# Routed feed-forward: rows gathered by sorted token numbers, and the first expert's weights split inside the routing stage

## The chip, the cores and the metric

The kernel runs on 1 core of one Trainium2 chip. The metric is the device time of one execution in microseconds (us). PE is the matmul engine (TensorE), DVE is VectorE, ACT is ScalarE, POOL is GpSimd, SP is the queue that issues most transfers. The kernel took 1010.33 us (median of 3 runs, 1007.84 to 1013.25).

## The reference

Three stages follow each other. The first is a delta-rule attention over 4 batches, 8 heads, 768 positions and head size 48. Its output is laid out as 3072 rows (tokens) of 384 numbers. The second stage sends each row to one of 8 experts:

```python
xn = x / (norm(x) + 1e-6); en = expert_emb / (norm(expert_emb) + 1e-6)
logits = xn @ en.T / tau                  # 3072 x 8
expert_idx = argmax(logits)               # one expert for each row
gate_w = softmax(logits)[expert_idx]
for e in range(8):
    mask = expert_idx == e
    out[mask] = gate_w[mask] * (relu(x[mask] @ w1[e]) @ w2[e])   # 384 -> 1024 -> 384
```

The third stage is dense: `elu(x @ w_in) @ w_out`, 384 to 2048 to 384, for all 3072 rows.

## The kernel before, in words

The program is four blocks one after the other: `attention`, `route`, `experts`, `dense`. In each block every engine has its own list of instructions, written out in order. Between two blocks all engines meet: none begins the next block before each has come to the end of its list.

`attention` works on 24 items (6 chunks of 128 positions by 4 batches). ACT's `keep_rows` (line 569) copies the output of item n into `xrows[:, n]`, so at the end 24 tiles of 128 tokens lie in SBUF. A row has 385 places; the last holds the token's number.

`route` (line 781) turns the 24 tiles (PE, line 879), copies them from PSUM (DVE `keep_tile`, line 970), multiplies them by the expert embeddings (PE, line 888) and squares the rows for the norms (ACT, line 930). Then a chain of small DVE instructions, each waiting for the one before it (`link`), makes the one-hot choice, the gate of each token, and, by a matmul with a triangle of ones (lines 917 and 918), the place of each token in the order sorted by expert (`place`, line 1029). At its end `tiles` holds three whole numbers for each expert: the number of its first tail, how many tails it has, and its first column.

`experts` (line 1043) first multiplies each row by its gate (DVE 12 tiles, line 1315; ACT 12, line 1268). POOL scatters the 24 tiles to their sorted places in DRAM (line 1173). Meanwhile the nine pieces of the first expert's weights are loaded into a ring of 3 buffers (SP, line 1156). ACT makes the high float16 half of each (`high`, line 1260) and DVE the low half (`low`, line 1311). Each engine then reads 24 whole numbers from `tiles` into registers (`shares`, line 1132, a `value_load` each). When all scatters have landed, SP loads the sorted rows back (line 1162). PE turns them (line 1186), ACT (line 1275) and DVE (line 1324) split them into two float16 halves `x_t`.

Then comes `group` for each expert: its first 352 columns in 8 steps m. Step m has `hidden(m)` (9 matmuls, line 1202) and, from m = 2 on, `output(m - 2)` (9 matmuls, line 1213). ACT and DVE split the hidden values and, one piece a step, the next expert's weights. What lies beyond 352 columns goes through `tail`, 64 columns at a time, in a loop over registers. `dense` follows, PE-bound to the end.

## Time and profile before

| | |
|---|---|
| median of 3 runs | 1010.33 us |
| profiled execution, its own time | 1009.19 us |
| span of its instructions | 1007.2 us |
| PE busy | 889.9 us (88%) |
| DVE, ACT busy | 564.8, 561.4 us (56% each) |
| POOL busy | 238.7 us (24%) |
| DMA read, written | 67.76 MB, 9.45 MB |

The span is counted from the first to the last instruction of the profiled execution; 1.99 us of its own time lie around the span. In the page's row of 40 slices each digit is the busy share of a slice of 25.2 us in tenths, and PEclk is the granted TensorE clock in tenths of full speed.

### The profile page before, as it was taken

How to read it: one execution, taken by the hardware profiler on the slowest of the kernel's cores; microseconds unless marked ns; L12 is line 12 of the kernel's file. 1: busy time of each engine (PE TensorE's matmuls, PEld its weight loads, DVE VectorE, ACT ScalarE, POOL GpSimd, SP SyncE). 2: the span in 40 equal slices, each digit the busy share in tenths (PEclk: the TensorE clock that was granted, in tenths of full speed). 3: DMA queues.
4: the chain of work that ended last, by engine and by line, in shares of the span. 5: the costliest groups of instructions: out<-in, count | busy, mean ns of one | idle time of the engine just before them, and what ended most of it. 6: DMA issues, size and time to landing. Idle time of an engine off the chain costs nothing. (4 is left out here: it accounts for less than half of the span.)

```text
span 1007.2 us, 27397 instructions
## 1 busy us (share of the span) xinstructions
PE 889.9 (88%) x11523; PEld 604.7 (60%) x11523; DVE 564.8 (56%) x998; ACT 561.4 (56%) x1045; POOL 238.7 (24%) x291
## 2 busy tenths in 40 slices
PE   3799898999979206999999999999999999999997
PEld 3688787888865104666666676555555555555553
DVE  7678787777645635666655632544444444444443
ACT  3677677777735425666666643545454454544543
POOL 5466666656541271000000000001001010010101
PEclk9899999999998657999999999999999999999999
DMA  8144333332100267554554400000000000000000
GB/s 309 55 124 128 114 110 121 111 103 72 42 2 2 90 242 265 158 157 141 154 154 142 136 1 2 1 1 32 1 1 33 1 31 0 0 31 0 32 1 31
DMA packets 38108, 78.80 MB, mean 78 GB/s; under 512 B 3816, under 2 KB 26480, under 8 KB 38000
## 3 DMA queue, kind: packets, MB, share of 16 engines
q1 hardware_dynamic: 34928, 67.77, 21.6%
q0 software_dynamic: 3072, 9.45, 2.5%
q8 instruction: 85, 1.39, 0.6%
q14 instruction: 23, 0.19, 0.1%
HBM read 67.76 MB, written 9.45 MB: 77 GB/s over the span
## 5 line engine op out<-in xcount | busy, mean ns | idle before, releaser
L1411 PE MATMUL bankH<-rows_or_y,wd 128*128 128x512 f16 (+1 forms) x864 | 201.7, 379 | 1.7 <-PEq L1050 1.7
L1423 PE MATMUL bankO<-wd,gd_hi 128*128 128x384 f16 x768 | 187.4, 326 | 1.3 <-DVE gd_lo L1500 0.7
L1411 PEld LDWEIGHTS bankH<-rows_or_y,wd 128*128 128x128 f16 x864 | 84.5, 98 | 93.7 <-issue 1.8
L1423 PE MATMUL bankO<-wd,gd_lo 128*128 128x384 f16 x384 | 125.2, 326 | 0.0
L656 DVE CAST_PREDICATED merge<-pair_mask,bankA 128x512 f16<-128x512 uint16 x120 | 85.2, 710 | 49.4 <-PE bankA L378 48.7
L1423 PEld LDWEIGHTS bankO<-wd,gd_hi 128*128 128x128 f16 x768 | 74.6, 98 | 62.7 <-DVE gd_lo L1500 3.5
L1527 POOL DMA_INDIRECT out<-o_rows,dest x24 | 25.7, 1069 | 343.3 <-ACT o_rows L1477 337.8
L1493 DVE SCALAR_TENSOR_TENSOR gd<-hd_exp,hd 128x512 f32<-128x512 f32 x96 | 66.4, 692 | 66.8 <-ACT hd_exp L1463 66.8
L1500 DVE SCALAR_TENSOR_TENSOR gd_lo<-gd,gd_hi 128x512 f16<-128x512 f32 x96 | 66.4, 692 | 64.4 <-ACT gd_hi L1471 64.4
L1471 ACT ACTIVATE gd_hi<-gd 128x512 f16<-128x512 f32 x96 | 60.4, 630 | 69.0 <-DVE gd L1493 69.0
L1461 ACT ACTIVATE hd<-bankH 128x512 f32<-128x512 f32 x96 | 57.2, 596 | 71.1 <-PE bankH L1411 71.0
L1202 PE MATMUL bankM<-xs_t,we 128*128 x576 | 94.0, 313 | 1.6 <-DVE xs_t L1324 1.6
L1213 PE MATMUL bankM<-h_hi,we 128*128 128x352 f16 x384 | 93.7, 312 | 0.0
L1463 ACT ACTIVATE hd_exp<-hd_neg 128x512 f32<-128x512 f32 x96 | 60.4, 629 | 47.9 <-DVE hd_neg L1490 47.9
L553 ACT CAST x_inv<-bankA 128x512 f16<-128x512 f32 x96 | 56.0, 583 | 47.7 <-PE bankA L389 47.7
L557 ACT CAST y_inv<-bankA 128x512 f16<-128x512 f32 x120 | 70.8, 590 | 13.5 <-PE bankA L400 11.7
L1490 DVE TENSOR_SCALAR hd_neg<-hd 128x512 f32<-128x512 f32 x96 | 40.9, 426 | 66.1 <-ACT hd L1461 66.0
L1202 PEld LDWEIGHTS bankM<-xs_t,we 128*128 128x128 f16 x576 | 55.9, 98 | 30.7 <-issue 1.8
L1311 DVE SCALAR_TENSOR_TENSOR we<-stage,we 128x768 f16<-128x768 f32 (+1 forms) x56 | 60.0, 1074 | 19.9 <-ACT we L1260 19.9
L378 PE MATMUL bankA<-x_inv,bt_hi 128*128 128x64 f16 x960 | 49.8, 195 | 20.9 <-DVE merge L656 14.3
L1516 POOL COPY dest<-perm 128x4 int32<-128x4 int32 (+1 forms) x6 | 1.5, 254 | 252.1 <-SPq L1364 243.5
L1333 DVE TENSOR_TENSOR h_lo<-h,h_hi 128x352 f16<-128x352 f32 x64 | 33.5, 523 | 47.9 <-ACT h L1284 47.9
(199 smaller groups left out, 1631.6 us busy)
## 6 DMA issues: line engine op xcount, KB each, us to landing
kq_t<-in_kq_rows SPq DMA_DIRECT2D x24, 512.0 KB, 4.4
stage<-in_moe_w SPq DMA_DIRECT2D x24, 512.0 KB, 3.7
stage<-in_moe_w SPq DMA_DIRECT2D x32, 384.0 KB, 3.8
k_tok<-in_k_pad SPq DMA_DIRECT2D x24, 384.0 KB, 3.5
rows_or_y<-x_sorted SPq DMA_DIRECT2D x12, 385.0 KB, 7.8
k_norm<-in_k_tok SPq DMA_DIRECT2D x24, 192.0 KB, 2.5
v_in<-in_v_tok SPq DMA_DIRECT2D x24, 192.0 KB, 2.5
stage<-in_moe_w_in SPq DMA_DIRECT2D x8, 384.0 KB, 3.5
```

Of the source, the lines that this page charges most:

```text
L557: nc.scalar.copy(half_cols(y_inv[:, it.b], i, True), as_blocks(y_bank[:, :], i)).then_inc(s_yv[i], 1)
L656: nc.vector.copy_predicated(half_cols(merge[:, i], i, False), pair_mask[:, i, :].rearrange("p (n b) -> p n b", b=2 << i).unsqueeze(1) .to_ ...
L1202: last = nc.tensor.matmul(h_bank[m % 2][:, 0:GROUP], we1[:, par, a, c, P * m:P * m + P], xs[b][:, c, :], start=c == a == b == 0, stop=c == ...
L1213: last = nc.tensor.matmul(y_bank[c][:, 0:GROUP], we2[:, par, a, m, P * c:P * c + P], (h_lo if b else h_hi)[:, m % 4, :], start=m == a == b ...
L1311: nc.vector.scalar_tensor_tensor(out=dst[1], in0=src, scalar=SC, in1=dst[0], op0=ALU.mult, op1=ALU.subtract).then_inc(s_lo, 1)
L1411: last = nc.tensor.matmul(h_bank[f % 4][:, :], wd1[:, a, c, P * f:P * f + P], y_t[:, b, c, bass.ds(blk * NB, NB)], start=c == a == b == 0, ...
L1423: last = nc.tensor.matmul(o_bank[s][:, 0:DM], (g_lo if a else g_hi)[:, f % 4, P * s:P * s + P], wd2[:, b, f, :], start=f == a == b == 0, s ...
L1461: nc.scalar.activation(h[:, f % 4], h_bank[f % 4][:, :], ACT.Copy, scale=1 / SC / SC).then_inc(s_h, 1)
L1463: nc.scalar.activation(h_exp[:, f % 4], h_neg[:, f % 4], ACT.Exp).then_inc(s_exp, 1)
L1471: nc.scalar.activation(g_hi[:, f % 4], g_32[:, f % 4], ACT.Copy, scale=SC).then_inc(s_gh, 1)
L1493: nc.vector.scalar_tensor_tensor(out=g_32[:, f % 4], in0=h_exp[:, f % 4], scalar=-1.0, in1=h[:, f % 4], op0=ALU.add, op1=ALU.max).then_inc ...
L1500: nc.vector.scalar_tensor_tensor(out=g_lo[:, f % 4], in0=g_32[:, f % 4], scalar=SC, in1=g_hi[:, f % 4], op0=ALU.mult, op1=ALU.subtract).th ...
```

## The change

The rows go to DRAM in token order while the attention runs: SP stores each tile as ACT finishes it, so the attention block ends when the last store has landed. The first three weight pieces are loaded behind it. `route` also splits the first expert's nine pieces (ACT and DVE, between their own steps) and computes one thing more: besides a token's place, the token number and the gate that belong to each sorted place. They are moved there by two runs of 24 matmuls with one-hot matrices, which DVE (`at_tile`, `at_lane`) and POOL (`moved`) make. POOL then gathers the sorted tiles from DRAM, 6 inside `route` and 18 inside `experts`, with a ring of 8 semaphores. In `experts` only three tiles are gated, turned and split before the first expert's group begins. The other 21 follow inside its steps, three in each of steps 0 to 6. The numbers in `tiles` are no longer read at the block's start: PE reads them in the 8 steps of the first group (one in step 0, three in each other step), ACT and DVE read three in each expert's group, one in each of steps 2, 3 and 4. The scatter to DRAM, the wait for it and the reload are gone.

```diff
+            def keep_rows(it):
+                sp.wait_ge(s_o, it.n + 1)
+                sp.dma_start(x_rows[P * it.n:P * it.n + P, :], xrows[:, it.n, :]).then_inc(s_kept, 16)
...
+                if it.n == 0:
+                    sp.wait_ge(s_tok, 3)
...
+                if it.n >= 0:
+                    keep_rows(it)
 
             each_item(-SQUARE, body)
+            for j in range(NSLOT):
+                weights.load(sp, 0, j)
+            sp.wait_ge(s_kept, 16 * NT)
...
+            for f in range(2):
+                nc.gpsimd.iota(tok_id[CH * f:CH * f + CH].rearrange("p c b -> p (c b)"),
+                               pattern=[[P, NCH], [CH, 2], [2 * S, 2]], base=S * f, channel_multiplier=1).then_inc(s_tok, 1)
+                pool.wait_ge(s_tok, f + 1)
+            nc.gpsimd.tensor_copy(xrows[:, :, DM], tok_id[:].rearrange("p c b -> p (c b)")).then_inc(s_tok, 1)
...
+    def load(self, sp, e, j):
+
+        need(sp, self.ready, NPC * e + j - NSLOT + 1)
+        src, dst = self.piece(e, j)
+        sp.dma_start(dst, src).then_inc(self.staged[j % NSLOT], 16)
+
...
+def gather_tile(nc, pool, pers, x_rows, s_row, t):
+
+    need(pool, s_row[t % RING], 16 * (t // RING))
+    nc.gpsimd.indirect_dma_start(
+        out=pers["xrows"][:, t, :], out_offset=None,
+        in_=x_rows, in_offset=bass.IndirectOffsetOnAxis(ap=pers["source"][:, t:t + 1], axis=0)).then_inc(s_row[t % RING], 16)
...
             sp.dma_start(tau_in[:], tau.to_broadcast([P, 1])).then_inc(s_tau, 16)
+            for j in range(NSLOT, NPC):
+                weights.load(sp, 0, j)
...
+            def onto_tiles(of):
+                return of.unsqueeze(2).to_broadcast([P, NT, NT])
+
+            pool.wait_ge(s_at, 1)
+            nc.gpsimd.tensor_tensor(moved[:, :, 0], at_tile[:], onto_tiles(number[:]), ALU.mult).then_inc(s_mn, 1)
+            pool.wait_ge(s_g16, 2)
+            for a in range(2):
+                nc.gpsimd.tensor_tensor(moved[:, :, 1 + a], at_tile[:], onto_tiles(gate_16[:, a]),
+                                        ALU.mult).then_inc(s_mn, 1)
+            pool.wait_ge(s_src, 1)
+            for t in range(AHEAD):
+                gather_tile(nc, pool, pers, x_rows, s_row, t)
...
-            onehot = work[:, 4].rearrange("p t e -> p (t e)")
-            nc.tensor.matmul(m_bank[0][:, 0:192], before[:], onehot, start=True, stop=True)
-            nc.tensor.matmul(m_bank[1][:, 0:192], ones[:], onehot, start=True, stop=True).then_inc(s_mp, 1)
+            pe.wait_ge(s_pool, 1)
+            counted = onehot[:].rearrange("p e t -> p (e t)")
+            nc.tensor.matmul(m_bank[0][:, 0:192], ones[:], counted, start=True, stop=True)
+            nc.tensor.matmul(m_bank[1][:, 0:192], less_all[:], counted, start=True, stop=True).then_inc(s_mp, 1)
+
+            pe.wait_ge(s_mn, 1)
+            for t in range(NT):
+                if t % LANES == 0:
+                    pe.wait_ge(s_al, t // LANES + 1)
+                last = nc.tensor.matmul(lt_bank[0][:, 0:NT], at_lane[:, t, :], moved[:, t, 0, :],
+                                        start=t == 0, stop=t == NT - 1)
+            last.then_inc(s_np, 1)
+            pe.wait_ge(s_mn, 3)
+            for t in range(NT):
+                last = nc.tensor.matmul(lt_bank[1][:, 0:2 * NT], at_lane[:, t, :],
+                                        moved[:, t, 1:3, :].rearrange("p a t -> p (a t)"), start=t == 0, stop=t == NT - 1)
+            last.then_inc(s_gp, 1)
...
+                if t >= 4:
+                    act.wait_ge(s_act, t)
+                nc.scalar.activation(sq_junk[:, t % 4], xrows[:, t, 0:DM], ACT.Square, accum_out=ss[:, t:t + 1]).then_inc(s_act, 1)
+                if t in (5, 11, 17):
+                    weights.high(act, 0, t // 6)
...
+            for j in range(NSLOT, NPC):
+                weights.high(act, 0, j)
...
+                if t in (9, 13, 17):
+                    weights.low(dve, 0, t // 4 - 2)
...
+                weights.low(dve, 0, t - 5 * GT + 3)
+            weights.low(dve, 0, 7)
+            weights.low(dve, 0, 8)
...
+            link(nc.vector.tensor_scalar(gate_u[:], mx[:, 2], SC, None, ALU.mult))
+            nc.vector.tensor_copy(gate_16[:, 0], gate_u[:]).then_inc(s_g16, 1)
 
             dve.wait_ge(s_mp, 1)
...
+            link(nc.vector.tensor_tensor_scan(incl[:].rearrange("p e t -> p (e t)"), m_bank[0][:, 0:192],
+                                              zero192[:], 0.0, ALU.add, ALU.add))
+            link(nc.vector.tensor_tensor(work[:, 6].rearrange("p t e -> p (t e)"),
+                                         incl[:].rearrange("p e t -> p (e t)"), m_bank[1][:, 0:192], ALU.add))
+            link(nc.vector.tensor_tensor(work[:, 7].rearrange("p t e -> p (t e)"),
+                                         work[:, 6].rearrange("p t e -> p (t e)"),
+                                         onehot[:].rearrange("p e t -> p (e t)"), ALU.mult))
+            link(nc.vector.tensor_reduce(pos_f[:], work[:, 7].rearrange("p t e -> p (t e)")
+                                         .rearrange("p (e t) -> p t e", e=E_N), axis=AX.X, op=ALU.add))
+            link(nc.vector.tensor_copy(pos_i[:, 0], pos_f[:]))
+            nc.vector.tensor_scalar(pos_i[:, 2], pos_i[:, 0], 7, None, ALU.logical_shift_right).then_inc(s_pi, 1)
+            nc.vector.tensor_scalar(pos_i[:, 1], pos_i[:, 0], P - 1, None, ALU.bitwise_and).then_inc(s_pi, 1)
+            dve.wait_ge(s_pi, 2)
+            nc.vector.tensor_tensor(at_tile[:], lane[:, 0:NT].unsqueeze(1).to_broadcast([P, NT, NT]),
+                                    pos_i[:, 2].unsqueeze(2).to_broadcast([P, NT, NT]), ALU.is_equal).then_inc(s_at, 1)
+            for t in range(0, NT, LANES):
+                nc.vector.tensor_tensor(at_lane[:, t:t + LANES], lane[:].unsqueeze(1).to_broadcast([P, LANES, P]),
+                                        pos_i[:, 1, t:t + LANES].unsqueeze(2).to_broadcast([P, LANES, P]),
+                                        ALU.is_equal).then_inc(s_al, 1)
+            dve.wait_ge(s_g16, 1)
+            nc.vector.tensor_tensor(gate_16[:, 1], gate_u[:], gate_16[:, 0], ALU.subtract).then_inc(s_g16, 1)
+            dve.wait_ge(s_np, 1)
+            nc.vector.tensor_scalar(source[:], lt_bank[0][:, 0:NT], float(MID), None, ALU.add).then_inc(s_src, 1)
+
+            link(nc.vector.memset(start[:], 0.0))
+            dve.wait_ge(s_gp, 1)
+            link(nc.vector.tensor_copy(gate_u[:], lt_bank[1][:, 0:NT]))
+            nc.vector.tensor_tensor(gate[:], gate_u[:], lt_bank[1][:, NT:2 * NT], ALU.add)
+            link(nc.vector.tensor_copy(start[:, 1:E_N], incl[:, 0:E_N - 1, NT - 1]))
...
+        def sorted_in_step(m):
+            first = FIRST + PER_STEP * m
+            return range(min(first, NT), min(first + PER_STEP, NT))
+
+        def share(eng, e, k):
+
+            if e == 0 and k != 1:
+                return 0
+            low, high = ((0, TAILS), (1, TAILS), (0, NTOK))[k]
+            return eng.value_load(tiles[0:1, e:e + 1, k], min_val=low, max_val=high)
+
+        def over_experts(eng, group, tail, soon):
+
+            at = [[None, None, None] for e in range(E_N)]
+            at[0] = [0, None, 0]
+
+            def shares_in_step(e, m):
+
+                if soon and e == 0:
+                    for k in range(3):
+                        if at[m][k] is None:
+                            at[m][k] = share(eng, m, k)
+                elif not soon and m in (2, 3):
+                    at[e][m - 2] = share(eng, e, m - 2)
+                elif not soon and m == 4 and e + 1 < E_N:
+                    at[e + 1][2] = share(eng, e + 1, 2)
...
+            for t in range(FIRST):
+                sort_tile(t)
+            pe.wait_ge(s_tl, FIRST)
...
+                    if e == 0:
+                        for t in sorted_in_step(m):
+                            sort_tile(t)
+                    shares_in_step(e, m)
                 output(FC - 2)
                 output(FC - 1)
+                if e == 0:
+                    pe.wait_ge(s_tl, NT)
+                    pe.wait_ge(s_pad, 1)
...
+            gate_tile(2)
+            sort_tile(0)
+            sort_tile(1)
+            gate_tile(5)
...
+            gate_tile(0)
+            gate_tile(1)
+            sort_tile(0)
+            sort_tile(1)
+            gate_tile(3)
+            sort_tile(2)
+            gate_tile(4)
...
+                    shares_in_step(e, m)
+                    if e == 0:
+                        for t in sorted_in_step(m):
+                            sort_tile(t)
+                        for t in sorted_in_step(m + 1):
+                            if not gated_by_scalar(t):
+                                gate_tile(t)
                     low(e + 1, m)
+                if e == 0:
+                    nc.vector.tensor_copy(perm[:], xrows[:, :, DM]).then_inc(s_perm, 1)

```

## Rows read from the trace of the kernel before

**Rows 1.** The page: PE's busy tenths over 40 slices of the span.

```profile
PE   3799898999979206999999999999999999999997
```

**Rows 2.** Windows: stretch, length, busy us by engine, clock, DMA share, GB/s.

```profile
343.30:383.10 39.80, 0.00 (x0) 0.00 (x0) 13.35 (x21) 14.26 (x23) 28.64 (x25) 0.50 0.67 235
383.10:399.50 16.40, 13.75 (x72) 10.29 (x72) 13.54 (x49) 11.22 (x24) 0.00 (x0) 0.78 0.95 345
399.50:421.00 21.50, 21.49 (x145) 14.12 (x145) 12.38 (x16) 13.52 (x26) 0.00 (x0) 1.00 0.52 138
```

**Rows 3.** Timeline (start, length, engine, instruction), from the attention's end to the sort.

```profile
304.55 0.48 ACT L569 COPY rows_or_y<-bankA 128x384 f32<-128x384 f32 x1 [7.02 <-PE bankA L465]
...
305.30 0.35 SPq L850 DMA_DIRECT2D emb<-in_moe_expert_emb  x1
...
343.80 4.04 DVE L1315 TENSOR_SCALAR rows_or_y<-rows_or_y,gate 128x384 f32<-128x384 f32 x12 [0.55 <-PEq L789]
...
344.87 3.09 POOL L1173 DMA_INDIRECT x_sorted<-rows_or_y,place  x1 [36.40 <-ACT rows_or_y L1268]
...
353.47 1.96 POOL L1173 DMA_INDIRECT x_sorted<-rows_or_y,place  x1 [0.30 <-issue]
...
377.37 0.96 POOL L1173 DMA_INDIRECT x_sorted<-rows_or_y,place  x1 [0.30 <-issue]
```

**Rows 4.** Timeline of DVE and PE up to the sort.

```profile
367.58 0.96 DVE L1311 SCALAR_TENSOR_TENSOR wd<-stage,wd 128x768 f16<-128x768 f32 x1 [1.59 <-ACT wd L1260]
383.46 0.15 DVE L1322 CAST perm<-rows_or_y 128x1 int32<-128x1 f32 x1 [14.92 <-DMA rows_or_y<-x_sorted]
...
383.11 2.92 PE L1186 MATMUL bankM<-ident,rows_or_y 128*128 128x128 f32 x12 [45.09 <-DMA rows_or_y<-x_sorted]
```

**Rows 5.** Lines, 343.3 to 400: busy, mean ns, then idle before.

```profile
L1324 DVE TENSOR_TENSOR xs_t<-bankM,xs_t 128x384 f16<-128x384 f32 x24 | 12.9, 550 | 2.4 <-ACT xs_t L1275 2.1
L1275 ACT CAST xs_t<-bankM 128x384 f16<-128x384 f32 x24 | 11.2, 479 | 19.7 <-PE bankM L1186 19.1
```

**Rows 6.** Tile k_norm: time from issue to landing of its 192 KB transfers.

```profile
DMA to landing us min/median/max: 2.1/2.5/10.3
```

**Rows 7.** Timeline of PE and DVE inside the routing stage.

```profile
326.52 1.53 PE L879 MATMUL bankR<-ident,rows_or_y 128*128 128x128 f32 x12
...
331.96 0.68 DVE L993 COPY l_t<-bankR 64x512 f32<-64x512 f32 x1 [2.86 <-PE bankR L888]
...
337.16 0.18 DVE L1017 TENSOR_SCALAR gate<-mx 128x24 f32<-128x24 f32 x1
...
338.45 0.56 DVE L1021 TENSOR_TENSOR_SCAN incl<-tot_et,zero 128x192 f32<-128x192 f32 x1
339.04 0.36 DVE L1024 TENSOR_TENSOR excl<-incl,tot_et 128x192 f32<-128x192 f32 x1
339.44 0.61 DVE L1025 TENSOR_TENSOR work<-bankR,excl 128x192 f32<-128x192 f32 x1
```

**Rows 8.** The page's transfers: piece of the weights, KB each, us to landing.

```profile
stage<-in_moe_w SPq DMA_DIRECT2D x32, 384.0 KB, 3.8
```

**Rows 9.** Line 319 on POOL: duration in ns, least/median/most.

```profile
L319 POOL TENSOR_TENSOR u<-w,rate x24: 827/829/831, 46.2 to 300.4; 128x384 f32<-128x384 f32 x24
```

**Rows 10.** Lines of the first group, 399.5 to 421.

```profile
L1311 DVE SCALAR_TENSOR_TENSOR we<-stage,we 128x768 f16<-128x768 f32 (+1 forms) x7 | 7.5, 1073 | 1.6 <-ACT we L1260 1.6
...
L1260 ACT ACTIVATE we<-stage 128x768 f16<-128x768 f32 (+1 forms) x7 | 6.6, 944 | 0.3 <-DMA stage<-in_moe_w 0.3
L1333 DVE TENSOR_TENSOR h_lo<-h,h_hi 128x352 f16<-128x352 f32 x8 | 4.2, 523 | 6.1 <-ACT h L1284 6.1
L1283 ACT ACTIVATE h_hi<-bankM 128x352 f16<-128x352 f32 x8 | 3.7, 466 | 7.1 <-PE bankM L1202 7.1
```

**Rows 11.** PE windows in the attention: length, busy, clock, DMA share.

```profile
24.00:28.00 4.00, 2.37 (x45) 1.00 0.18 49
28.00:32.00 4.00, 2.11 (x36) 0.58 0.00 0
```

331 lines of the change are left out of this document (171 added, 160 removed).

## The prediction

> **What bounds the kernel now.** I read the page's 40 slices first. PE is busy in nine tenths of nearly every slice, and falls to 2, 0 and 6 tenths in the three slices from 327 to 403 us [rows 1]. The windows show what this hole is. From 343.3 to 383.1 us PE does nothing while POOL works for 28.64 us; from 383.1 to 399.5 PE turns the sorted tiles; from 399.5 on PE is full at clock 1.00, and the first expert's group takes 21.5 us [rows 2]. So everything before the first group that ends later or earlier moves the whole end, and behind 421.0 us nothing is changed that PE waits for. The timeline names the chain of the hole: 24 scatters from POOL, 344.87 to 378.3 us, each 0.96 us and 0.30 us apart [rows 3], the wait for the last to land, the reload, and the sort, whose first transpose starts at 383.11 [rows 4]. The change must be judged by one number: when does the first group's last matmul end, now 421.0 us on this trace?
>
> **The change part by part.** Times are on the axis of the trace.
>
> 1. *End of the attention.* The last tile is copied at 304.55 + 0.48 = 305.03, and the next block starts at 305.30 [rows 3]. Now SP stores that tile (192.5 KB) and the block ends when it has landed. The nearest transfers of this size (192 KB, read) land in 2.1 to 2.5 us [rows 6]; with issue and writing I take +3.0 (bounds 2.1 and 4.5, since three 512 KB loads are issued right behind it). The 23 stores before it cost nothing: SP's wait for item n's copy comes ahead of its wait for item n+1's residual, and that residual is later anyway, because PE's `queries_by_state` waits for the same copy. The three loads fill the time of this wait. POOL's token numbers move to the start of the attention, where POOL waits for the first keys; without that cover they would cost under a microsecond.
>
> 2. *Weights in the routing stage.* Before, all nine pieces hid under the scatters. Three of the nine pairs now lie between the copies of tiles 8 to 19, where DVE waits for PE. Six lie between the last copies and DVE's next step, the copy of the logits at 331.96 [rows 7]. The third low half delays the norm chain by about 1.1 us. Then the ring of three buffers decides: piece 8 is issued when the low half of piece 5 is done, and lands 3.8 us later [rows 8]; high 0.94 and low 0.96 follow [rows 4, 10]. Tiles 20 to 22 with lows 3 to 5 end near 332.3 before the shift of step 1; 332.3 + 3.8 + 0.9 + 1.0 = 338.0, against 331.96: +6.0 (bounds: +3, if DVE's own work alone counted; +9, if three loads in a row were each late).
>
> 3. *Places, numbers and gates.* From the logits' copy to the end of the gate chain 5.4 us as before (337.34 - 331.96 [rows 7]), +0.2 for one more copy: 331.96 + 3.0 + 6.0 + 5.6 = 346.5. The counts in float16 are hidden behind it. Then the scan from PSUM 0.81 (0.56, and 0.25 for PSUM as in 0.61 against 0.36 [rows 7]), sum 0.61, product 0.36, reduction 0.35, three small conversions 0.54, `at_tile` 0.72 (576 elements at the 0.96 us of 768 [rows 4]) and links 0.2: 3.6, so 350.1. Four `at_lane` of 768 elements: 3.9, to 354.0. POOL makes the gate products only after the low half of the gates, which DVE issues behind `at_lane`: 354.2. Each of the two takes 0.83 x 576/384 = 1.25 [rows 9], and they stand ahead of the gathers in POOL's list; with 0.6 for collisions of POOL and DVE the first gather starts at 357.3. (Bounds: 355.0, when only the numbers' matmuls count, and 361, at twice the time for each product.)
>
> 4. *Gathers.* I price one as a scatter: 0.96 + 0.30 [rows 3]. The first scatter took 3.09 us, but it ran from 344.87 to 347.96 beside DVE's 12 gatings, which ended at 347.84 [rows 3]; I read it as held up by them, not as a first-use cost, and take 0.96 (other end 3.09). The Trainium skill ("SBUF — State Buffer", section "SBUF: two separate sides") says that a DVE instruction in a two-port mode locks GpSimd out while it writes descriptors; by that rule, and the trace agrees, the first gather costs what the others cost, and by a first-use cost the sum would be 2.1 us later. The sixth gather ends at 357.3 + 5 x 1.26 + 0.96 = 364.6. The block waits for it, not for DVE, whose list is over near 362. 0.5 us between the blocks: 365.1. The other 18 gathers are issued beside the group, until 388, and stay ahead of it: they need 3 x 1.26 = 3.8 us a step.
>
> 5. *Three tiles instead of 24.* Gate 0.34, three transposes at the low clock 0.94, cast 0.48, low half 0.55 [rows 5], then two more tiles at 0.9: 4.2. The group begins at 369.3, where it began at 399.5.
>
> 6. *The first group becomes longer.* PE has its 21.5 us [rows 2] and 21 tiles more at 1.53 / 4 = 0.38 [rows 7], 8.0. It also has 22 reads of `tiles` into registers, and a queue that reads a register issues no matmul. Their price isn't a row. DVE did 24 of them between 368.54 and 383.46, so one costs at most 14.92 / 24 = 0.62 us; and DVE began 0.35 us later than PE (383.46 against 383.11) on the same landed transfer [rows 4], which I take as a sign that its reads had only just ended. So 0.62 each: 13.6 us. PE comes out of an idle stretch at the low clock, as at 383 (0.78 over the sort [rows 2]): +2.0. What PE still holds in its queue at each read: -1.5. Sum 21.5 + 8.0 + 13.6 + 2.0 - 1.5 = 43.6. ACT has 2 x 0.47 + 3 x 0.48 + 0.5 + 0.94 = 3.9 us in a step, DVE 0.52 + 3 x 0.55 + 2 x 0.34 + 1.07 = 3.9 [rows 5, 10]; both stay under PE's 3.8 + 1.9 = 5.7. In the later groups one read in each of steps 2 to 4 on ACT and DVE fits into the 2.7 us of a step: nothing.
>
> Sum: 369.3 + 43.6 = 412.9 against 421.0, 8.1 us earlier. The profiled execution would go from 1009.19 to 1001.1; its own time is 1.14 us under the median of the runs shown, 1010.33, so the median becomes **1002.2 us**.
>
> The Trainium skill ("DMA: Bandwidth & Descriptors", section "Latency and other measured facts") gives a `tensor_load` a floor of about 600 ns and says that the compiler unrolls four to amortize it. The floor is what the rows bound. The second half speaks for three reads in a row costing little more than one; by it PE would lose 8 x 0.6 = 4.8 us instead of 13.6.
>
> **The rivals.**
>
> *Reads are cheap, or overlap within a step.* At 0.2 us each PE would need 21.5 + 8.0 + 4.4; the same comes of one 0.62 us wait a step. Then ACT and DVE bound the seven steps with sorting, 3.9 and 0.3 for waits each: 7 x 4.2 + 5.4 for step 7 and the last outputs + 1.5 for the clock = 36.3, end 405.6, 15.4 earlier: 994.9. For it: the 14.92 us are only an upper bound. Against it: DVE's late 0.35 us.
>
> *Reads are dear on PE: slower.* PE's 24 reads had all of 343.7 to 383.1, so one may cost up to 1.6 us. Place: the end of every step of the first group, with the next step's matmuls queued behind. The change turns slower where 22 reads exceed 421.0 - 369.3 - 30.0 = 21.7 us, from 0.99 us each. At 1.3 the group ends at 427.9, 6.9 later: 1017.
>
> *Late gathers.* The sorting of step 6 needs the last tile. Last issue 357.3 + 23p + 0.5, landing 3.8 [rows 8], gate to low half 1.9, and 9.0 us of PE after it: 421.0 is reached at p = 2.11. At the 1.96 + 0.30 of one scatter [rows 3] it ends at 424.5, 3.5 later: 1013.8. Against it: 23 of 24 scatters were far quicker.
>
> *The clock falls in the group.* PE would be busy for 3.8 of 5.7 us. In the attention's start the clock fell to 0.58 after a stretch with 2.37 of 4 us busy, which itself was at 1.00 [rows 11]. Half the eight steps at the low level: +15.4, 1017.
>
> *It evens out.* The routing terms at their upper bounds (1.5 + 3.0 + 3.7): within 0.5 us of before, 1010. That the change doesn't do what it says would show as a scatter left over; I give it nothing.
>
> **How the numbers follow.** Forecast 0.43, with its own range of 997 to 1007; cheap reads 0.22; dear reads 0.12; late gathers 0.06; low clock 0.07; even 0.10. Half a per cent of this kernel, 5 us, is about what a measurement can tell from no change. Faster by more (under 1005.3): nearly all of the forecast and the cheap reads, 0.61. Within: the even case and the mild forms of the others, 0.21. Slower: 0.18. The range must hold the cheap end and reach half of the slow cases: 994 to 1015.
>
> **What would show it.** Step 1: the first `route` instruction near 308.3. Step 2: the logits' copy near 341.0. Steps 3 and 4: the first gather near 357.3, taking 0.96 and not 3.09; the first instruction of `experts` near 365. Step 5: the group's first matmul near 369. Step 6: PE idle with no engine named, about 1.9 us at the end of each of steps 1 to 7 of that group, and its last matmul near 413; one gap of 0.6 would show the reads as overlapping, gaps of 4 as dear. PE waiting for DVE's gatings or for a gather would show the third rival, a clock under 1.00 from 375 on the fourth. The prediction is wrong if the group ends later than 418 or earlier than 408, or if `dense` changes its length.

## The result, and the profile after

The changed kernel takes 1007.96 us (median of 20 runs, 1004.92 to 1014.94), the kernel before, measured beside it, 1012.52 us (20 runs, 1007.84 to 1016.37). The ratio is 0.9961 with an interval of 0.9948 to 0.9975: 4.6 us faster by the medians, where 8.1 were forecast. On a second chip the changed kernel took 1007.46 against 1012.97 us, ratio 0.9936 (0.9912 to 0.9961). The direction was right and the time lies inside the forecast's range (994 to 1015 us), but the gain is about half of the forecast one.

The execution profiled of the changed kernel has a span of 1011.7 us and an own time of 1013.44 us, 5.5 us over its median, while the one of before lies under its median. So I compare stretches and not ends. The page's slices for PE and its clock, of the changed kernel (those of before: [rows 1]):

```profile
PE   3788888889985925999999999999999999999997
...
PEclk9999999899995866999999999999999999999999
```

The hole is now two slices of 2 and 5 tenths, where [rows 1] has 2, 0 and 6. But in the attention PE has 8 in all of the third to the ninth slice, and five of these had 9; nothing there was meant to change. Windows of the changed kernel from the routing block on (stretch, length, busy us of PE, of PE's weight loads, of DVE, ACT and POOL, each with its number of instructions, then granted clock, DMA share, GB/s; compare [rows 2]):

```profile
323.71:360.57 36.86, 29.19 (x115) 14.37 (x115) 23.18 (x48) 22.85 (x64) 3.03 (x13) 0.85 0.31 99
360.57:376.81 16.24, 2.40 (x33) 1.51 (x34) 12.79 (x31) 0.76 (x2) 4.06 (x3) 0.55 0.00 0
...
386.93:391.09 4.16, 2.15 (x10) 1.79 (x10) 2.81 (x7) 2.64 (x7) 2.86 (x3) 0.50 0.75 253
391.09:425.38 34.29, 32.02 (x207) 22.32 (x208) 26.80 (x53) 25.04 (x53) 17.11 (x16) 0.92 0.66 204
```

They are: block start to the copy of the logits, then to the first gather, then (behind the gathers) the three tiles, then the first group. The first group is PE-bound: 32.02 us busy of 34.29. What ends at 425.38 here ended at 421.0 before (and at 420.28 in a second trace of the changed kernel, below), outside the 408 to 418 that the prediction allowed itself. Taken apart, with the prediction's values:

| stretch, us | before | predicted | changed kernel |
|---|---|---|---|
| start to the last copy | 305.03 | 305.03 | 320.38 |
| last copy to first `route` instruction | 0.3 | 3.3 | 3.3 |
| first `route` instruction to the logits' copy | 26.7 | 32.7 | 36.9 |
| logits' copy to the first gather | | 16.3 | 16.2 |
| first gather to the sixth's end | | 7.3 | 7.5 |
| to the first instruction of `experts` | | 0.5 | 2.7 |
| `experts` until the first group | | 4.2 | 4.2 |
| first group | 21.5 | 43.6 | 34.3 |
| last copy to the end of the first group | 116.0 | 107.9 | 105.0 |
| from there to the end of the execution's own time | 588.2 | 588.2 | 588.1 |

From here on, "the stretch" is the time from the last copy of the attention to the end of the first group, the part that was worked out. It gains 11.0 us, more than the 8.1 forecast, and the attention, taken as unchanged, gives about half of it back. What follows the stretch takes 587.9 to 588.2 us in every profile of this study. That allows a better measure of the attention than one trace: median time, less what follows the stretch, less the stretch, both from the kernel's own trace (the changed kernel's stretch repeats within 1 us: 105.0 and 106.0 in two traces). I call it the attention by the median. Before: 1012.5 - 588.2 - 116.0 = 308.3 (second chip 308.8). Changed: 314.9 (second chip 313.4). So it is 5 to 7 us longer. It is an estimate, since it takes the stretch from one execution and the time from others, and a coarse one: the runs below have seven more kernels or repeats whose attention has instruction for instruction the changed kernel's list, and over all nine it lies between 309.9 and 315.0 us. The kernel before, measured beside them, has 308.5 to 309.7. So the stores' cost by this measure is 1 to 7 us, of which the changed kernel itself shows 5 to 7.

Where does the attention lose it? Hardly in waits for data or for another engine: from the trace before to those of the changed kernel PE's waits for DMA grow by 1.8 and 1.0 us and those for DVE shrink by about 2. What grows is idle time with no releaser, by 8.8 and 6.1 us, and PE's busy time, by 7.5 and 4.5 us. Timeline of PE in the changed kernel:

```profile
91.86 1.09 PE L380 MATMUL bankA<-kq_t 48*64 48x128 f32 x28
94.76 0.44 PE L380 MATMUL bankA<-kq_t 48*64 48x128 f32 x4 [1.81 <-issue]
```

A run of 32 like matmuls stops after the 28th for 1.81 us and waits for nothing that the profile shows. The windows behind it, with the clock in the last columns but two:

```profile
92.50:94.50 2.00, 0.45 (x16) 0.20 (x5) 0.43 (x1) 0.38 (x1) 0.00 (x0) 1.00 0.15 55
94.50:96.50 2.00, 1.74 (x40) 1.57 (x40) 0.96 (x2) 0.70 (x2) 0.33 (x1) 0.85 0.02 6
96.50:98.50 2.00, 2.00 (x35) 1.91 (x35) 1.60 (x4) 1.73 (x3) 1.88 (x4) 0.50 0.03 8
```

This stop is paid twice: the granted clock falls to its lower level (0.50, 1.2 of 2.4 GHz) behind it. Not each one is: the mean clock up to the last copy is 0.98 before, 0.96 and 0.98 in the two traces of the changed kernel, so how much of the busy time's growth is the clock stays open. Such stops stand in the kernel before too, and within the same groups of matmuls: one of them takes 0.67 us in the kernel before and 2.31 us in the changed one. Summed over the attention they are 6.1 us before, 14.9 and 12.2 in the two traces of the changed kernel. What they wait for is worked out under step 1 of the account.

### The profile page after: what moved, and what is told of

Its sections match the earlier page's. It is cut to its first block and busy times, and to the rows that moved or that the text cites. A ratio compares the mean times of both kernels' runs of the same rounds, so it can differ in the third digit from the quotient of the medians.

```text
span 1011.7 us, 27536 instructions
## 1 busy us (share of the span) xinstructions
PE 901.2 (89%) x11569; PEld 614.3 (61%) x11569; DVE 570.4 (56%) x991; ACT 558.0 (55%) x1041; POOL 240.9 (24%) x298
## 5 line engine op out<-in xcount | busy, mean ns | idle before, releaser
L1702 POOL DMA_INDIRECT out<-o_rows,dest x24 | 25.6, 1068 | 343.3 <-ACT o_rows L1652 337.8
L1349 PE MATMUL bankM<-xs_t,we 128*128 (+1 forms) x576 | 96.0, 316 | 3.7 <-issue 2.0
L1361 PE MATMUL bankM<-h_lo,we 128*128 128x352 f16 x192 | 60.0, 312 | 0.0
```

Of the source, the lines that this page charges most:

```text
L1349: last = nc.tensor.matmul(h_bank[m % 2][:, 0:GROUP], we1[:, par, a, c, P * m:P * m + P], xs[b][:, c, :], start=c == a == b == 0, stop=c == ...
L1361: last = nc.tensor.matmul(y_bank[c][:, 0:GROUP], we2[:, par, a, m, P * c:P * c + P], (h_lo if b else h_hi)[:, m % 4, :], start=m == a == b ...
```

## The experiments

Each ran beside the kernel before on the same chip; ratios are to it. "Stops" is the sum of PE's idle time named issue up to the last copy, in the run's one trace. Where a run is set against the changed kernel, that one has 1007.96 and, in its second measurement, 1007.46 us.

### Stores alone, from the kernel before

```diff
+            def keep_rows(it):
+                sp.wait_ge(s_o, it.n + 1)
+                sp.dma_start(x_rows[P * it.n:P * it.n + P, :], xrows[:, it.n, 0:DM]).then_inc(s_kept, 16)
...
+            sp.wait_ge(s_kept, 16 * NT)
```

(The wait is at the end of SP's routing list; the sort is as before and nobody reads the stored rows.)

> The kernel before, with one part of the change: SP stores each finished tile (384 of its 385 columns) to DRAM during the attention, and waits for the last landing only inside the routing stage. Theory A (the stores make the attention longer, by stopping PE's instruction stream: gaps named issue): the median is about 6 us longer than before, and the last copy of the attention's rows comes well after 305 us, with more issue gaps on PE than the 3 us of the trace before. Theory B (the attention's length varies by itself and the profiled execution after was an unlucky one): no difference in the median beyond 1 us. Theory C (SP comes late with its loads because it waits for each copy): the same cost as A, but PE and POOL wait for DMA.

Measured: 1015.98 us, ratio 1.0031 (1.0010 to 1.0051), last copy 308.0, stops 8.4, stretch 119.8. None of the three theories was met in full. The stretch lost 3.8 us, which would explain the whole time: the attention by the median, 308.1, is not longer than before (308.5 on this chip). The trace itself has the attention 3 us longer than the trace before, with 2.3 us more of stops. I come back to this run, which doesn't quite fit what the others show.

### Late stores, from the changed kernel

```diff
-                if it.n >= 0:
-                    keep_rows(it)
...
             each_item(-SQUARE, body)
+            each_item(0, keep_rows)
```

> The kernel after, with all 24 stores issued behind the attention's last load instead of one after each item. The stores then stand in a row ahead of the routing stage: 4.7 MB at 190 to 380 GB/s, 12 to 25 us, less the 3.3 us they cost now. Theory A: the last copy of the attention's rows comes near 305 us, as before, and the net is 2 to 15 us slower than after. Theory B: the attention in this trace is anywhere between 305 and 320, and the median is 9 to 22 us above after. Theory C: as A.

Measured: 999.96 us, ratio 0.9863 (0.9836 to 0.9891), last copy 307.9, stretch 105.9. All three theories had it slower; it is 8 us faster. The stretch is that of the changed kernel, so all 8 us come from the attention (306.0 by the median). SP reaches the stores only when its last load is issued: 21 of them go from 262.1 to 275.4 us, the last three as their tiles are copied. So the same bytes are still stored inside the attention, but beside a small part of it.

### Embeddings first, twice

```diff
-            for j in range(NSLOT):
-                weights.load(sp, 0, j)
...
             sp.dma_start(emb[:], expert_emb).then_inc(s_in, 16)
             sp.dma_start(tau_in[:], tau.to_broadcast([P, 1])).then_inc(s_tau, 16)
-            for j in range(NSLOT, NPC):
+            for j in range(NPC):
                 weights.load(sp, 0, j)
```

> The kernel after, with the first three weight pieces loaded behind the expert embeddings and tau in the routing stage, not ahead of them at the attention's end. If the embeddings (12 KB) wait behind 1.5 MB of weights, ACT's wait for them falls from 4.2 us after the stage's start to about 1.5, DVE's first tile copy comes 2.7 us earlier, and the whole becomes 2 to 3 us shorter. If the low clock at the stage's start is what delays it, less than 1 us is gained. The weights still arrive before the sixth square.

Measured: 1000.06 us, ratio 0.9873 (0.9848 to 0.9898), last copy 307.4, stretch 102.2. The gain over the changed kernel is 8 us, where 2 to 3 were expected. First timeline row: ACT in the changed kernel, whose routing block starts at 323.67; second: here, where it starts at 310.09.

```profile
327.93 0.52 ACT L1070 ACTIVATE emb_sq<-emb 8x384 f32<-8x384 f32 x1 [7.55 <-DMA emb<-in_moe_expert_emb]
```

```profile
311.60 0.52 ACT L1068 ACTIVATE emb_sq<-emb 8x384 f32<-8x384 f32 x1 [4.20 <-DMA emb<-in_moe_expert_emb]
```

The 12 KB of embeddings wait behind three loads of 512 KB: ACT begins with them 4.3 us after the block's start in the changed kernel, 1.5 us here, as expected. DVE's tile copies stand behind the embeddings' norm in its list. From the first `route` instruction to the logits' copy it is 34.7 us here, 36.9 in the changed kernel; the stretch gains 2.8. The other 5 of the 8 us were the attention again, in which no instruction differs. So I ran it again:

> The kernel with the embeddings loaded ahead of the weight pieces (1000.1 us, last copy 307.4) once more on another chip and with another trace. If its short attention was the chance of that chip or of that trace, the median is 1003 to 1006 now and the last copy at 310 to 316, as the changed kernel less the 3 to 4 us of its routing stage. If it belongs to the kernel, the median is 999 to 1001 again and the last copy at 306 to 309, though no instruction of the attention differs from the changed kernel's.

Measured: 1001.38 us, ratio 0.9905 (0.9873 to 0.9937), last copy 311.8, stretch 101.2. The attention by the median is 309.9 and 312.2 in the two. A part was chance; 1 to 5 us against the changed kernel's 313.4 to 314.9 stay unexplained. The next run, with the same stores in the attention, has 310.3: so far goes the scatter of this measure.

### Three gathers in the routing block, or none

```diff
-AHEAD = 6
+AHEAD = 3
```

> The kernel after, with 3 of the gathers in the routing stage and 21 in the next instead of 6 and 18. If the end of a block waits for POOL's list alone and the 2.65 us between the blocks have another cause, the next block begins 3.8 us earlier, 2.65 us behind the third gather's end. If the end of the block waits until the last gather has landed, the gap is again about 2.6 us, and also the same 3.8 us are gained up to there; what tells the two apart is the gap in a kernel with none in flight (0.5 us before). The other tiles arrive 1.25 us apart and later by the length of that gap; the group's steps 0 and 1 may then wait for rows. Net 2 to 4 us faster than after.

Measured: 1009.03 us, ratio 0.9976 (0.9949 to 1.0004), stretch 110.6. It was expected 2 to 4 us faster than the changed kernel and is 1 us slower. The block of experts began 3.8 us earlier behind the first gather than in the changed kernel, but the group began 10.75 us after the block's start instead of 4.2. DVE's gating of tile 3 stands ahead of the low half of tile 2 in its list, and here it waited 5.16 us for tile 3's gather.

> No gather is issued inside the routing block: all 24 stand at the head of the experts' block. Theory (the 2.65 us between the end of the sixth gather and the experts' first instruction are the wait for that gather's landing, since a block's end waits for the transfers that POOL has issued): the gap is gone, the experts' block starts within 0.6 us of the last instruction of the routing block, DVE's or POOL's, and the first matmul of the group comes about as late as in the changed kernel or up to 4 us later. Rival (the gap is a fixed cost of the block's end behind POOL instructions): a gap of 2 us or more again.

Measured: 1010.88 us, ratio 0.9981 (0.9956 to 1.0007), stretch 108.8. The last instruction of the routing block and the next block's start, in this kernel:

```profile
375.40 0.17 DVE L1217 CAST tiles<-start 128x8 int32<-128x8 f32 x1
...
376.10 0.19 ACT L1414 COPY prime<-ident 128x1 f32<-128x1 f32 x1 [17.66 <-PEq L891]
```

0.53 us, where the changed kernel has 2.67 behind its sixth gather. The gap is 2.56 to 2.74 us in all the other runs with gathers in the routing block. So it belongs to gathers still in flight: a block's end costs 0.5 us here, plus what the last gather needs to land.

### The changed kernel again

> The changed kernel once more, as it is, beside the kernel before on the same chip, and with a second trace. Theory (the stretch from the attention's end to the first tail gains 11 us, 116.0 to 105.0, and the attention itself pays some of it back, because SP's stores and POOL's token numbers disturb it): the time is 1007 to 1009 against 1012.5, and the second trace has the stretch at 105.0 again, with the attention's last copy anywhere between 308 and 320. Rival (the 320.4 us of the first trace is what the changed attention costs): the last copy ends at 319 to 321 again. Second rival (chance of one execution, the change costs the attention nothing): the time is 1001 to 1003.

Measured: 1007.46 us, ratio 0.9936 (0.9912 to 0.9961), last copy 314.3, stops 12.2, stretch 106.0. The gain of the stretch repeats, the 320.4 us of the first trace are the highest last copy of all 18 traces, and the attention is longer all the same.

### Later splits

```diff
-            for j in range(NSLOT, NPC):
+            for j in range(NSLOT, 6):
                 weights.high(act, 0, j)
...
+            for j in range(6, NPC):
+                weights.high(act, 0, j)
...
-            weights.low(dve, 0, 7)
-            weights.low(dve, 0, 8)
...
+            for j in range(6, NPC):
+                weights.low(dve, 0, j)
```

> The last three low halves of the first expert's weights are made by DVE behind the source numbers of the gathers, and ACT makes the last three high halves behind its exponentials; all else as in the changed kernel. Theory (step 2 of the prediction was too small because these splits stand ahead of the logits' copy on DVE): the logits' copy comes about 5 us earlier after the block's start, 32 instead of 36.9 us, the rest of the chain keeps its length, and the time is about 1003. Rival (the chain behind it waits for the embeddings or the ring of weight pieces all the same): same time as the changed kernel. Second rival (DVE comes too late to the gatings of the experts' block, as it still makes three low halves beside the gathers): the logits' copy is 5 us earlier, but the block's end or the group begins no earlier.

Measured: 1007.32 us, ratio 0.9935 (0.9912 to 0.9959), stretch 105.0. From the first `route` instruction to the logits' copy it takes 35.6 us instead of 36.9 and 37.6. Of this 0.7 us went again between `at_tile` and the first gather and 0.5 in the gathers, beside which DVE now works. The first rival holds: about the same time, where 1003 was the theory. As long as the embeddings come late, the tiles do; with early embeddings the same edit takes the logits' copy from 33.6 or 34.7 us down to 30.1 (four edits together, below).

### All reads first

```diff
+            read_all(pe)
             for t in range(FIRST):
                 sort_tile(t)
...
-                    for k in range(3):
-                        if at[m][k] is None:
-                            at[m][k] = share(eng, m, k)
+                    at[m] = early[m]
```

> PE reads all 22 numbers into registers at the start of the experts' block, ahead of the first sorting, and none inside the first group. If a read costs 0.62 us, as the prediction took it, PE's first sorting transpose comes 13.6 us after the block's start and the group loses nothing but gains 13.6 us from 34.3. Theory (a read costs PE 0.1 us or less in the group, since each step's idle is 0.2 to 0.3 us for three of them): the group keeps 33.5 to 34.3 us; the transposes come 1 to 4 us late if the reads wait for each other, and the time is within 3 us of the changed kernel. Rival (reads are dear, and hidden in the group behind matmuls that PE still holds in its queue): the group keeps its length and the transposes come 13 us late, so the time is about 10 us longer.

Measured: 1018.61 us, ratio 1.0053 (1.0030 to 1.0076). The block of experts starts at 385.30. Timeline of PE here, then of the changed kernel's second trace (block start 381.82):

```profile
400.19 2.15 PE L1335 MATMUL bankM<-ident,rows_or_y 128*128 128x128 f32 x9 [24.04 <-issue]
403.86 2.82 PE L1354 MATMUL bankM<-xs_t,we 128*128 128x352 f16 x9 [1.51 <-DVE xs_t L1487]
```

```profile
385.97 2.82 PE L1349 MATMUL bankM<-xs_t,we 128*128 128x352 f16 x9 [1.41 <-DVE xs_t L1482]
...
392.03 1.37 PE L1331 MATMUL bankM<-ident,rows_or_y 128*128 128x128 f32 x9 [0.90 <-issue]
```

The transposes waited 24.04 us for nothing that the profile names; in the changed kernel the row shown has 0.90 us behind the reads of a step, and a later step 0.16. The first transpose comes 14.9 us behind the block's start, where it came 0.6 us behind it: (14.9 - 0.6) / 22 = 0.65 us a read, one after the other (0.68 if the 0.6 us, which were a wait for DVE's gating, ran beside the reads). The first group is 31.5 us long, 2.8 shorter than the changed kernel's 34.3, which is 0.13 us a read. The clock is 0.92 in this group and in the changed kernel's (0.96 in its second trace). So a read has about the price that I gave it, and inside the group four fifths of it are hidden. The likeliest reason is the one this run's rival gave, that PE works on matmuls already in its queue while a read is under way; no view shows the queue. The theory of this run, cheap reads, was wrong: the time is 11 us above the changed kernel's.

The Trainium skill ("DMA: Bandwidth & Descriptors", section "Latency and other measured facts") has a floor of about 600 ns for a `tensor_load`, amortized over four. The 0.65 us agree with the floor; the 14.3 us of 22 reads in a row are about 22 times that floor, so nothing was amortized between them here.

### Four edits together

Embeddings first, late stores, later splits, and the low half of the gates made ahead of `at_tile`.

> Four edits in one: the nine weight pieces are loaded behind the embeddings, the stores are issued by SP in a list of their own behind its last load of the attention, the last three splits stand behind the source numbers, and the low half of the gates is made ahead of the tile and lane matrices. Theory (the parts add up: late stores and early embeddings gave 8 us each against the changed kernel, of which the stretch shows 2.7 for the embeddings, the splits give 5, the gates 2): the stretch from the attention's end to the first tail is 95 to 98 us instead of 105, and the time 992 to 996. Rival (the first two share one cause, the attention's length, and the parts don't add up): 997 to 1000.

Measured: 997.08 us, ratio 0.9836 (0.9804 to 0.9869), last copy 310.7, stretch 98.8. The rival holds. The stretch comes close to adding up, down to 30.1 us before the logits' copy. The earlier gates gave nothing: from `at_tile` to the first gather 8.0 us against 7.8. The attention did not add up: 310.2 us by the median, where the late stores alone had 306.0.

### The loads at the head of the routing block

```diff
+            for j in range(NSLOT):
+                weights.load(sp, 0, j)
             sp.dma_start(emb[:], expert_emb).then_inc(s_in, 16)
```

> The first three weight pieces are issued by SP at the head of the routing block, still ahead of the embeddings, instead of behind the attention's last store; nothing else differs from the changed kernel. With the embeddings ahead of them (the run with the embeddings first) the kernel gained 8 us, of which its trace shows 2.8 in the routing stage and the rest in the attention, where no instruction differs. Theory (the embeddings' wait is the smaller part; the attention is longer or shorter by how the PE's instructions are supplied, which depends on what lies in the program and not on the order of these loads): the routing stage gains nothing (the logits' copy 40 to 41 us after the last copy, or 3 later, since the loads no longer run beside the wait for the last store), and the attention's last copy is at 305 to 309 as in the run with the embeddings first; time 1003 to 1006. Rival (the attention's length is the same in all kernels that store in it, and the embeddings' order was worth all 8 us): last copy at 314 to 320, time 1007 to 1011.

Measured: 1009.62 us, ratio 0.9961 (0.9945 to 0.9977), last copy 314.1, stretch 106.6, 315.0 by the median. Theory and rival both missed in part: the attention is the changed kernel's (the rival), but the order of the embeddings isn't worth 8 us either, since it gave 2.8 us in the stretch.

### Stores in the routing block

From the four edits together, one more:

```diff
-            each_item(0, keep_rows)
-            sp.wait_ge(s_kept, 16 * NT)
...
             for j in range(NPC):
                 weights.load(sp, 0, j)
+                if j % 3 == 2 and j < 8:
+                    for t in range(4 * j - 8, 4 * j + 4):
+                        sp.dma_start(x_rows[P * t:P * t + P, :], xrows[:, t, :]).then_inc(s_kept, 16)
...
+            pool.wait_ge(s_kept, 16 * NT)
             for t in range(AHEAD):
```

> The kernel with the four edits, but the 24 stores are issued by SP in the routing block: 12 behind the third weight piece, 12 behind the sixth; POOL waits for all of them ahead of its first gather, and the attention neither stores nor waits for a store. Theory (the stores' traffic makes PE's stops for instructions in the attention longer, and each stop costs more than itself because the clock falls behind it): the last copy is at 304 to 306 as in the kernel before, the stops named issue sum to about 6 us, the routing block starts 0.3 us behind the last copy instead of 2.7, and the gathers don't wait, since 4.7 MB at about 200 GB/s are written in 24 us and 46 us lie before the first gather; time 988 to 991 against 997. Rival (the attention's length has nothing to do with the stores): last copy at 308 to 311, time about 994. Second rival (the stores hold up the weight pieces behind them on the same queue): the logits' copy comes 33 us or more after the block's start instead of 30, which gives back 3 us or more.

Measured: 991.46 us, ratio 0.9791 (0.9770 to 0.9813), last copy 303.7, stops 7.2, stretch 97.9. This is the fastest kernel, 21 us under the one before. POOL's token numbers are still made at the attention's start, so they aren't what lengthened it. The price is in the second rival's place but smaller: 31.8 us before the logits' copy, not 30.1. Windows from 50 to 300 us, the changed kernel and then this one:

```profile
50.00:300.00 250.00, 220.97 (x5899) 197.05 (x5896) 177.91 (x305) 176.22 (x321) 150.52 (x179) 0.97 0.38 112
```

```profile
50.00:300.00 250.00, 223.31 (x6110) 198.37 (x6108) 182.09 (x314) 180.28 (x329) 156.05 (x184) 1.00 0.31 94
```

18 GB/s more is all that the stores add, where the sort before moved 345 GB/s [rows 2]; but more of the same work is done in the same 250 us without them. The clock, 1.00 instead of 0.97, is not what goes with the stores: over the same window the embeddings-first kernel has 1.00 with them (112 GB/s), the kernel before 0.99 without (94 GB/s). The first gathers here show one thing by the way (timeline of POOL, and what DVE does then):

```profile
352.28 1.62 POOL L867 DMA_INDIRECT rows_or_y<-x_rows,source  x1 [1.72 <-DVE source L1197]
354.21 1.22 POOL L867 DMA_INDIRECT rows_or_y<-x_rows,source  x1 [0.30 <-issue]
...
352.77 1.82 DVE L860 SCALAR_TENSOR_TENSOR wd<-stage,wd 128x768 f16<-128x768 f32 x2
```

Beside DVE's long halves a gather takes 1.62 and 1.22 us, the next one, behind the halves, 0.97.

### Full stores and one-row stores put back

From the last kernel: SP stores each tile in the attention a second time, into a table nobody reads, and waits for the last; then the same with one row of each tile.

```diff
+                sp.wait_ge(s_o, it.n + 1)
+                sp.dma_start(x_copy[P * it.n:P * it.n + P, :], xrows[:, it.n, :]).then_inc(s_kept, 16)
```

```diff
-                sp.dma_start(x_copy[P * it.n:P * it.n + P, :], xrows[:, it.n, :]).then_inc(s_kept, 16)
+                sp.dma_start(x_copy[P * it.n:P * it.n + 1, :], xrows[0:1, it.n, :]).then_inc(s_kept, 16)
```

> The fastest kernel so far (stores in the routing block, 991.5 us, last copy 303.7), with one thing put back: SP also stores each tile as ACT finishes it, into a second table that nobody reads, and the attention waits for the last of these stores. Theory (the stores' traffic meets PE's fetches of instructions): the last copy comes at 309 to 316, the stops named issue sum to 10 to 15 us instead of 7.2, the end of the attention gets its 2.7 us, and the time is 999 to 1004. Rival (the kernels with a long attention have it from something else, such as the place of the code): last copy 303 to 306, and the time 994 to 995, longer by the wait for the last store alone.

> The same, but each of the 24 additional stores writes one row (1.5 KB) instead of 128: SP has the same instructions and the same waits, and nearly no data moves. If the traffic is what lengthens the attention, the last copy stays at 303 to 306 and the time at 992 to 995. Rival (SP's added wait for ACT's copy lets the loads behind it start at another, worse moment): the last copy comes as late as with the full stores, 309 to 316, and the time is 997 to 1003.

Measured: full stores 1002.41 us, ratio 0.9911 (0.9883 to 0.9939), last copy 309.9, stretch 100.6, attention by the median 313.9, stops 9.6 (10 to 15 were expected); one-row stores 992.17 us, ratio 0.9803 (0.9780 to 0.9826), last copy 303.8, stretch 97.6, attention by the median 306.6, stops 6.4. The same instruction in both kernels (in the kernel before it has 1.42 us):

```profile
127.96 0.35 PE L395 MATMUL bankA<-x_inv,bt_hi 128*128 128x64 f16 x6 [2.25 <-issue]
```

```profile
123.35 0.35 PE L395 MATMUL bankA<-x_inv,bt_hi 128*128 128x64 f16 x6 [1.43 <-issue]
```

With SP's instructions and waits equal, the bytes alone cost 10.2 us: about 3 behind the last copy and 7 in the attention. So in this kernel the traffic of the stores costs the time, not their issue or SP's added waits. That the changed kernel loses by the same is carried over, not measured on it; its own run with late stores points the same way.

### Rows of 1536 bytes, and rows 2048 bytes apart

The copies of the run with full stores, with other rows:

```diff
-                sp.dma_start(x_copy[P * it.n:P * it.n + P, :], xrows[:, it.n, :]).then_inc(s_kept, 16)
+                sp.dma_start(x_copy[P * it.n:P * it.n + P, :], xrows[:, it.n, 0:DM]).then_inc(s_kept, 16)
...
-    x_copy = nc.dram_tensor("x_copy", (NTOK, XW), F32, kind="Internal").ap()
+    x_copy = nc.dram_tensor("x_copy", (NTOK, DM), F32, kind="Internal").ap()
```

> The run with stores in both places (1002.4 us against 992.2 with one-row stores), but the copies stored in the attention are 384 numbers (1536 bytes) a row, in a table of rows of 384, instead of 385 (1540 bytes): as in the kernel before with stores alone, whose time behind the attention explains all that it lost, so that its attention must be as long as before. Theory (bytes: 24 transfers of 192 KB meet PE's fetches, whatever their rows): the last copy comes at 309 to 316 and the time is 1000 to 1004 as with 385 numbers. Rival (rows of 1540 bytes are what makes the stores dear: their landing is 3.2 us in the changed kernel against 2.6 with 1536): last copy at 303 to 307, time 993 to 996.

> The same with 385 numbers a row again, but in a table whose rows are 512 numbers (2048 bytes) apart, so that each row begins at a multiple of 512 bytes and ends with 4 bytes over. If the place at which rows begin is what makes them dear, the time is 993 to 996; if it is the four bytes over, or the bytes as such, 1000 to 1004.

Measured: 998.27 us, ratio 0.9848 (0.9814 to 0.9883), stretch 98.5, last copy 311.0; and 999.10 us, ratio 0.9861 (0.9834 to 0.9888), stretch 100.2, last copy 307.9. Neither theory nor rival was met: both times lie between the 993 to 996 us of the one and the 1000 to 1004 of the other. By the median the attentions are 311.8 and 310.9, between the 306.6 of one-row stores and the 313.9 of full ones. By the ratios, rows of 1536 bytes cost some 5 us over one-row stores and full ones 11; but the interval of the first (0.9814 to 0.9883) overlaps that of the one-row stores and touches that of the full ones. So how much of the price is bytes and how much the row's form isn't settled. Why the attention of stores alone, whose rows are 1536 bytes too, looks unhurt by the median stays open.

## Why the prediction was wrong, step by step

1. *End of the attention.* The wait for the last store was right: 3.3 us. The step that failed is its next sentence, "The 23 stores before it cost nothing". It put at nothing what costs 5 to 7 us by the medians. It asked only who waits for SP's instructions, and that part held (one-row stores: 992.17 us against 991.46 without any). It didn't ask what else moves through the DMA engines. What PE lacks in the stops can be read from the traces. In the kernel without gathers in the routing block, PE stops at 80.58 and goes on at 83.33 us. DMA queues in 80.5 to 81.5, and the packets from 81.5 to 83.3:

```profile
DMA packets 13, 0.04 MB, mean 41 GB/s; under 512 B 6, under 2 KB 6, under 8 KB 12
...
q8 instruction: 1, 0.02, 5.8%
...
DMA packets 0, 0.00 MB, mean 0 GB/s; under 512 B 0, under 2 KB 0, under 8 KB 0
```

```profile
83.33 0.25 PE L419 MATMUL bankA<-y_inv,merge 128*128 128x64 f16 x3 [2.76 <-issue]
```

One packet of the instruction queue (16 KB) is moved at the start of the stop, behind a burst of data (DMA share 0.88 from 78 to 80), and then nothing moves until PE goes on. It begins at 81.04 and takes 0.93 us; PE goes on 1.36 us behind its end.

This is the rule and not one case. Each of the 18 traces has 54 such packets of queue q8 up to the last copy, one for some 250 of PE's 13440 matmuls and weight loads there. The traces have 229 stops together, and 190 of them end 1.1 to 1.8 us behind the end of such a packet, where chance would put about one in eight. A packet of a given place in the order (the 28th, say) always stops PE in the same group of matmuls, if it does at all; so the stops have fixed places. Most packets (782 of 972) stop nothing. What differs is the traffic ahead of them: in the 3 us before the packet the DMA engines were busy for 0.29 of the time on average where no stop followed, 0.75 where a stop of 0.8 us or more did. And over the 18 traces the last copy comes later the more stops there are, about 1.5 us for each us of stops, from 303.7 us with 7.2 of stops to 320.4 with 14.9. The late stores fit: their burst from 262 us on meets only two or three packets, and stops behind the 49th and 50th packet stand in the two kernels with that burst alone.

So these stops are waits of PE for instructions that come late, and they come late behind data. Three things stay open: the link to the traffic is one of averages, besides the pair of runs with full and one-row stores; the traces don't show when a packet was asked for, and two stops at the attention's start (0.86 us near 26 us and 0.6 near 38) follow no such packet in most traces. The Trainium skill ("Runtime: NRT & Kernel Launch", section "Instruction fetch mechanics") says that the sequencer fetches instructions in 16 KiB blocks over its own DMA queue and that the cost of crossing a block is mostly hidden. The size agrees, and "mostly" does by count, as four of five packets stop nothing. But in this kernel the rest is not hidden: 8 of 54 packets in the kernel before and 13 in the changed one stop PE, for 0.2 to 2.3 us each, and 2.76 us in the stop above.

2. *Weights in the routing stage.* +6.0 was a term mis-sized, +10.2 measured, over my upper bound of +9. Some 2 to 4 us (34.7 and 33.6 against 36.9 and 37.6) were the embeddings behind 1.5 MB of weights. I had the loads down as filling the time of a wait, and so did not look at what was queued behind them, though the small transfer decides when DVE's list may begin.

3. *Places, numbers and gates.* 16.2 us against 16.3, though not each term: the one-hot in float16 took 1.03 us where 0.36 was usual, the lanes 4.5 against 3.9, and the two gate products with their collisions 2.5 against 3.1. That the sum is right is in part luck.

4. *Gathers.* 0.95 and 0.30 each, as in [rows 3], and the first took 1.18, not 3.09: that held. Beside DVE's halves they took 1.62 and 1.22. The rule that I cited (the Trainium skill, "SBUF — State Buffer", section "SBUF: two separate sides") has the port pair that DVE and GpSimd share as an exclusive lock; the trace agrees. The block's end was mis-sized, 2.67 us against 0.5. I knew that the attention would wait for its store to land and didn't apply the same to the gathers.

5. *Three tiles.* 4.2 us, as predicted. (The terms that the prediction lists add up to 4.1, and its 0.94 for the transposes stands in no row: 12 transposes took 2.92 us [rows 4], so three take 0.73.)

6. *The first group.* 34.3 us against 43.6, the largest miss. The 21.5 + 8.0 + 2.0 = 31.5 us without reads are just what the run with all reads first has. The price of a read was right, the term "What PE still holds in its queue at each read: -1.5" was not: it hid 11.5 of 14.3 us. So the first rival's sum for PE alone, 33.9 us, nearly came true (the 36.3 it forecast did not), and by another way than its own: reads are neither cheap nor do they overlap each other. Dear reads and late gathers did not come, and the low clock only in part: 0.92 over the group, or (1 - 0.92) x 34.3 / 0.5 = 5.5 us at the lower level.

The misses of steps 2, 4 and 6 sum to 4.2 + 2.2 - 9.3 = -2.9, which is the 105.0 against 107.9: that the stretch came within 3 us is luck, since 6.4 us too little and 9.3 too much stand against each other. Step 1's +5 to +7 then leaves of 11 and 10 us the 4.6 and 5.5 that the medians show (the attention by the median is worked out from these, so this is no second proof).

## What to carry to other kernels

A transfer that nobody waits for isn't free: where PE works through long lists of single instructions, ask what its traffic meets, PE's own instructions among it, and put it where PE is idle anyway (here the routing stage took 4.7 MB for 1.8 us). A stop in the middle of like matmuls with no releaser is worth laying beside the packets of the instruction queue. Price a register read by the matmuls ahead of it: full price with none, a fifth of it here behind the matmuls of a step. Look at what stands behind a big load on its queue, and at what is still in flight when a block ends.

## What was unexpected of the hardware

- PE stops in the middle of like matmuls, at the same places in all kernels here, for 0.2 to 2.8 us, and goes on 1.1 to 1.8 us behind the end of a 16 KB packet of the instruction queue. Some 4.5 MB of stores more in 250 us (112 instead of 94 GB/s, DMA share 0.37 instead of 0.31) made the attention some 7 us longer by the median, with SP's instructions the same.
- A register read costs PE 0.65 us in a row of 22 ahead of all matmuls, 0.13 us inside the group.
- A block's end behind gathers in flight takes 2.67 us, without them 0.53 us.
- A gather of 128 rows takes POOL 0.95 us alone, 1.22 to 1.62 beside DVE's halves of 768 elements.
